# Attention, dense MLP and routed experts: the gates move out of the token rows into an array of their own

### What does this kernel compute?

```python
def _moe2_ref(x, expert_emb, tau, w1, w2):            # x: (2304, 512), 8 experts, w1 (8, 512, 1024), w2 (8, 1024, 512)
    xn = x / (np.linalg.norm(x, axis=-1, keepdims=True) + 1e-06)
    en = expert_emb / (np.linalg.norm(expert_emb, axis=-1, keepdims=True) + 1e-06)
    logits = xn @ en.T / tau
    expert_idx = np.argmax(logits, axis=1)
    logits_shift = logits - logits.max(-1, keepdims=True)
    probs = np.exp(logits_shift)
    probs /= probs.sum(-1, keepdims=True) + 1e-09
    gate_w = probs[np.arange(N), expert_idx]
    out = np.zeros((N, D), dtype=np.float32)
    for e in range(E):
        mask = expert_idx == e
        h = np.maximum(x[mask] @ w1[e], 0.0)
        out[mask] = gate_w[mask, None] * (h @ w2[e])
    return out

def reference(**kwargs):
    attn_out = _attn_ref(**attn_kwargs)    # 4 x 8 heads, 576 positions, head size 64, causal window of 128, softmax
    B, H, S, D = attn_out.shape
    x = np.ascontiguousarray(attn_out.transpose(0, 2, 1, 3)).reshape(B * S, H * D)    # 2304 tokens x 512
    x = _moe_ref(x=x, **moe_kwargs)        # h = x @ w_in (512 x 2048); (h * clip(h + 3, 0, 6) / 6) @ w_out
    return _moe2_ref(x=x, **moe2_kwargs)
```

### What was edited?

The scratch rows shrink from 513 words to 512, and the gates get a scratch array of their own with 16 words a token, all 16 holding the same gate. VectorE writes the 16 copies into SBUF, and the two stores take them from there. Each of the 25 tiles of the expert stage gets a second indirect DMA (`fetch_gate`) that gathers its gates by the same list of tokens. GpSimd no longer waits for the gates' stores before it gathers rows; it waits for the first store only ahead of the gate gathers of tiles 0 and 1, which stand behind the first `split_x`, and for the second only ahead of those of tiles 2, 3 and 4, which stand together behind the first `put`. The row gather of tile 4 moves ahead of that `put`. A row gather waits for the transposes that read its buffer and no longer for ScalarE's copies. ScalarE's copy of the gates out of the gathered rows is dropped, and `take_rows` waits for the gate gather. The lists of tokens get four buffers where there were two.

```diff
--- before.py
+++ after.py
@@ -52,7 +52,7 @@
         eng.wait_ge(sem, count)
 
 
-def _program(nc, q, k, v, w_in, w_out, emb, tau, w1, w2, y_dram, en_dram, out):
+def _program(nc, q, k, v, w_in, w_out, emb, tau, w1, w2, y_dram, gate_dram, en_dram, out):
 
 
 
@@ -95,8 +95,7 @@
     EARLY_TILES, HOTS, AHEAD, LAST_WHOLE = NT - 2, 8, 2, 5
 
     PLACED = {4: (0, 3), 5: (3, 4), 6: (4, 7), 8: (7, 10), 9: (10, 13), 10: (13, NT - 2)}
-    PAD = 8
-    W = DM + 1
+    PAD, GW = 8, 16
 
     NC, RAWS = 4, 5
     PIECES = 2 * NC * E
@@ -280,24 +279,28 @@
         less_star, star_step_to, skip, jump = part(1), part(1), part(1), part(1)
         count_i, ntile_i, ntile, room = part(1, dt=I32), part(1, dt=I32), part(1, dt=BF16), part(1)
         tile_col, tile_expert, expert_end = part(ST, dt=I32), part(ST, dt=I32), part(E, dt=I32)
-        gates = part(ST)
+        gates = part(4 * GW)
 
         rel_i, far, rel = en[:, 0, 0:TB].bitcast(I32), en[:, 0, TB:2 * TB], en[:, 1, 0:TB]
         emb_rows, emb_sq = en[0:E, 3, :], en[0:E, 2, :]
-        zero_row = y[0:1, :, :].rearrange("p a n -> p (a n)")[:, 0:W]
+        zero_row = y[0:1, 0, :]
 
         w_raw = [en[:, (4 + i) % E, :] for i in range(WR)]
         flat = en[:].rearrange("p e d -> p (e d)")
-        x = [flat[:, i * W:(i + 1) * W] for i in range(2)]
-        xr, hid, hr = flat[:, 2 * W:2 * W + DM], flat[:, 2 * W + DM:2 * W + DM + FE], flat[:, 2 * W + DM + FE:2 * W + DM + 2 * FE]
-        ids, scatter_f, scatter_ids_all = (flat[:, 2 * W + DM + 2 * FE + i * COLS:2 * W + DM + 2 * FE + (i + 1) * COLS]
+        x = [flat[:, i * DM:(i + 1) * DM] for i in range(2)]
+        xr, hid, hr = flat[:, 2 * DM:3 * DM], flat[:, 3 * DM:3 * DM + FE], flat[:, 3 * DM + FE:3 * DM + 2 * FE]
+        ids, scatter_f, scatter_ids_all = (flat[:, 3 * DM + 2 * FE + i * COLS:3 * DM + 2 * FE + (i + 1) * COLS]
                                            for i in range(3))
         ids, scatter_ids_all = ids.bitcast(U32), scatter_ids_all.bitcast(U32)
+
+        gate_rows = [a.rearrange("p (t a) -> p t a", a=GW) for a in (dot_junk[:].bitcast(F32)[:, 0:EARLY_TILES * GW],
+                                                                     flat[:, E * DM - (NT - EARLY_TILES) * GW:E * DM])]
+        assert 3 * DM + 2 * FE + 3 * COLS + (NT - EARLY_TILES) * GW <= E * DM
         out_rows = [y[:, i, :] for i in range(2)]
         xeh, xel = xh[:, 0, 0:DM], xl[:, 0, 0:DM]
 
         hh, hl = ([a[:, 1:KC, :].rearrange("p a n -> p (a n)")[:, i * FE:(i + 1) * FE] for i in range(2)] for a in (xh, xl))
-        gather_ids, scatter_ids = sb("gather_ids", [P, 2], U32), sb("scatter_ids", [P, 2], U32)
+        gather_ids, scatter_ids = sb("gather_ids", [P, 4], U32), sb("scatter_ids", [P, 2], U32)
 
         ps_s = [bank(f"ps_s{i}") for i in range(2)]
 
@@ -379,7 +382,7 @@
         dve_sum, dve_delta, dve_first_col = sem("dve_sums"), sem("dve_jump"), sem("dve_first_columns")
         dve_star, dve_order, dve_number, dve_upto, dve_early, dve_diff = (sem(n) for n in (
             "dve_first_expert", "dve_order", "dve_numbers", "dve_upto", "dve_first_ids", "dve_logit_less_top"))
-        dve_den, dve_gate, st_gate = sem("dve_gate_den"), sem("dve_gate"), sem("st_gate")
+        dve_den, dve_gate, st_gate = sem("dve_gate_den"), sem("dve_gate"), [sem(f"st_gate{i}") for i in range(2)]
         dve_cnt, dve_nt, pe_end, dve_past, pe_table = (sem(n) for n in (
             "dve_count", "dve_tiles", "pe_ends", "dve_past", "pe_table"))
         dve_tab, dve_ids, dve_sc = sem("dve_table"), sem("dve_ids"), sem("dve_scatter_ids")
@@ -388,6 +391,7 @@
         w1_split, w2_split = loop_sem("w1_split"), loop_sem("w2_split")
         pool_i, pool_si = sem("pool_gather_ids"), sem("pool_scatter_ids")
         ld_x = [sem(f"ld_x{i}") for i in range(2)]
+        ld_gate = [sem(f"ld_gate{i}") for i in range(4)]
         pe_x, act_xh2, act_x, pool_x = sem("pe_xT"), sem("act_xT_hi"), sem("act_xT"), sem("pool_xT_lo")
         pe_up, pe_down = loop_sem("pe_up"), loop_sem("pe_out")
         act_r, pe_hT, act_hh, pool_hl = sem("act_relu"), sem("pe_hidT"), sem("act_hidT"), sem("pool_hidT_lo")
@@ -442,8 +446,8 @@
             return range(min(ALONE + 2 * m, W_PIECES), min(ALONE + 2 * m + 1, W_PIECES))
 
         def store_gates(eng, t0, t1):
-            eng.dma_start(y_dram[1 + t0 * P:1 + t1 * P, DM:DM + 1].rearrange("(t p) a -> p (t a)", p=P),
-                          gate_tok[:, t0:t1], allow_slow_non_contiguous=True).then_inc(st_gate, 16)
+            eng.dma_start(gate_dram[1 + t0 * P:1 + t1 * P, :].rearrange("(t p) a -> p t a", p=P),
+                          gate_rows[t0 > 0]).then_inc(st_gate[t0 > 0], 16)
 
         LAST = FC * (NBLK - 1)
 
@@ -483,7 +487,7 @@
             def store_y(blk):
                 for e in ev_y:
                     sp.wait_ge(e, blk + 1)
-                sp.dma_start(y_dram[1 + blk * TB:1 + (blk + 1) * TB, 0:DM].rearrange("(t p) d -> p t d", p=P),
+                sp.dma_start(y_dram[1 + blk * TB:1 + (blk + 1) * TB, :].rearrange("(t p) d -> p t d", p=P),
                              y[:]).then_inc(st_y, 16)
 
             def stores(it):
@@ -526,6 +530,7 @@
                 if it == FIRST - 1:
                     sp.wait_ge(pool_z, 3)
                     sp.dma_start(y_dram[0:1, :], zero_row).then_inc(st_zero, 16)
+                    sp.dma_start(gate_dram[0:1, :], zero_row[:, 0:GW]).then_inc(st_zero, 16)
                 if it == 3:
                     load_v(2)
                 if it == 1:
@@ -657,19 +662,31 @@
                     return pool.value_load(first_col[0:1, t:t + 1], min_val=0, max_val=COLS - 1)
                 return pool.value_load(tile_col[0:1, t:t + 1], min_val=0, max_val=COLS - 1)
 
+            def ids_of(t):
+                return gather_ids[:, t % 4:t % 4 + 1]
+
             def fetch(t):
                 s = t % 2
                 if t >= 2:
 
-                    pool.wait_ge(act_x, t - 1)
+                    pool.wait_ge(pe_x, t - 1)
                     pool.wait_ge(ld_x[s], 16 * (t // 2))
-                pool.tensor_copy(gather_ids[:, s:s + 1], ids[:, bass.ds(column(t), 1)]).then_inc(pool_i, 1)
+                    reach(pool, ld_gate[t % 4], 16 * (t // 4))
+                pool.tensor_copy(ids_of(t), ids[:, bass.ds(column(t), 1)]).then_inc(pool_i, 1)
                 pool.wait_ge(pool_i, t + 1)
 
                 n = EARLY_TILES * P if t < AHEAD else TOK
                 pool.indirect_dma_start(x[s], None, y_dram[0:1 + n, :],
-                                        bass.IndirectOffsetOnAxis(ap=gather_ids[:, s:s + 1], axis=0),
+                                        bass.IndirectOffsetOnAxis(ap=ids_of(t), axis=0),
                                         bounds_check=n, oob_is_err=False).then_inc(ld_x[s], 16)
+
+            def fetch_gate(t):
+                if t >= 4:
+                    pool.wait_ge(act_y, t - 3)
+                n = EARLY_TILES * P if t < AHEAD else TOK
+                pool.indirect_dma_start(gates[:, t % 4 * GW:(t % 4 + 1) * GW], None, gate_dram[0:1 + n, :],
+                                        bass.IndirectOffsetOnAxis(ap=ids_of(t), axis=0),
+                                        bounds_check=n, oob_is_err=False).then_inc(ld_gate[t % 4], 16)
 
             def split_x(t):
                 pool.wait_ge(act_x, t + 1)
@@ -693,31 +710,37 @@
 
             pool.wait_ge(dve_first_col, 1)
             pool.wait_ge(dve_early, 1)
-            pool.wait_ge(st_zero, 16)
+            pool.wait_ge(st_zero, 32)
             pool.wait_ge(st_y, 16 * (NBLK - 1))
-            pool.wait_ge(st_gate, 16)
             fetch(0)
             fetch(1)
             split_x(0)
+            pool.wait_ge(st_gate[0], 16)
+            fetch_gate(0)
+            fetch_gate(1)
             split_x(1)
             split_h(0)
 
             pool.wait_ge(dve_tab, 1)
             pool.wait_ge(dve_ids, 1)
             pool.wait_ge(st_y, 16 * NBLK)
-            pool.wait_ge(st_gate, 32)
             fetch(2)
             split_h(1)
             fetch(3)
             pool.wait_ge(dve_sc, 3)
             split_x(2)
+            fetch(4)
             put(0)
-            fetch(4)
+            pool.wait_ge(st_gate[1], 16)
+            fetch_gate(2)
+            fetch_gate(3)
+            fetch_gate(4)
             for t in range(AHEAD, ST):
                 if t + 1 < ST:
                     split_x(t + 1)
                 if t + 3 < ST:
                     fetch(t + 3)
+                    fetch_gate(t + 3)
                 split_h(t)
                 put(t - 1)
             put(ST - 1)
@@ -1206,7 +1229,7 @@
                 if blk == NBLK:
                     act.wait_ge(pe_yT, 2)
                 if blk == 1:
-                    act.wait_ge(st_zero, 16)
+                    act.wait_ge(st_zero, 32)
                 act.copy(y[:, 0, :], ps_y[0][:]).then_inc(ev_y[0], 1)
 
             def split_high(m):
@@ -1222,11 +1245,9 @@
                 act.wait_ge(pe_x, t + 1)
```

(20 more changed lines are left out.)

### Where does the old version spend its time?

One profiled execution on the slowest core, in us unless ns is written; L12 is line 12 of the kernel. 1 busy time (PEld: TensorE's weight loads), 2 busy tenths in 40 slices (PEclk: granted clock), 3 DMA queues, 4 the chain that ended last, 5 costly groups with the idle time before them and its releaser, 6 DMA issues.

```text
span 836.5 us, 19127 instructions
## 1 busy us (share of the span) xinstructions
PE 818.6 (98%) x6809; PEld 696.1 (83%) x6809; DVE 478.7 (57%) x1469; ACT 398.7 (48%) x1057; POOL 243.6 (29%) x261
## 2 busy tenths in 40 slices
PE   7999999999999999999999998999999999999996
PEld 5888888888888888888888887777888888888885
DVE  8755575665766656756565576676554434555000
ACT  5675555545455445554554335544344343434342
POOL 5992000000000000000000102286666566666432
PEclk9999999999999999999999999999999999999999
DMA  8764211102112111121100025475455544442100
GB/s 245 216 199 152 77 52 58 33 15 76 52 42 67 33 40 51 53 75 36 35 10 2 27 88 140 146 257 165 137 165 163 175 150 141 150 147 91 44 20 11
DMA packets 54429, 80.21 MB, mean 96 GB/s; under 512 B 11752, under 2 KB 28136, under 8 KB 54210
## 3 DMA queue, kind: packets, MB, share of 16 engines
q1 hardware_dynamic: 47986, 67.57, 26.6%
q0 software_dynamic: 4000, 11.29, 4.1%
q10 hardware_dynamic: 2352, 0.14, 0.3%
HBM read 69.51 MB, written 11.30 MB: 97 GB/s over the span
## 4 chain that ended last, share of the span: by engine, by line
PE 90%; DMA 3%; DVE 3%; issue 1%; POOL 1%; ACT 1%; POOLq 0%; SPq 0%; DVEq 0%; ACTq 0%
PE ps_h L860 24%; PE ps_y L877 22%; PE ps_h L1018 16%; PE ps_s L1048 15%; PE ps_out L805 4%; PE ps_s L763 3%; PE ps_y L1043 2%; DMA en_all<-y_scratch,gather_ids 1%; DMA y_scratch<-gate_tok 1%; PE ps_s L782 1%; PE ps_s L788 1%; DVE arena L1408 1%; PE ps_s L785 1%; PE ps_out L969 1%; PE ps_out L1048 0%
## 5 line engine op out<-in xcount | busy, mean ns | idle before, releaser
L860 PE MATMUL ps_h<-x_hi,win_hi 128*128 128x256 f32 x576 | 165.6, 295 | 0.1
L860 PE MATMUL ps_h<-x_lo,win_hi 128*128 128x256 f32 x576 | 158.5, 283 | 0.0
L860 PE MATMUL ps_h<-x_hi,win_lo 128*128 128x256 f32 x576 | 158.3, 283 | 0.0
L1179 ACT CAST gated_hi<-gated 128x256 fp32r<-128x256 f32 x144 | 58.7, 407 | 137.0 <-PE ps_y L877 94.8
L1452 DVE TENSOR_TENSOR gated_lo<-gated,gated_hi 128x256 fp32r<-128x256 f32 x144 | 65.4, 454 | 100.6 <-ACT gated_hi L1179 100.6
L860 PEld LDWEIGHTS ps_h<-x_hi,win_hi 128*128 128x128 f32 x576 | 107.8, 190 | 8.4 <-issue 2.7
L877 PE MATMUL ps_y<-wout_hi,gated_hi 128*128 128x512 f32 x288 | 114.3, 397 | 0.0
L877 PE MATMUL ps_y<-wout_hi,gated_lo 128*128 128x512 f32 x288 | 114.0, 396 | 0.0
L636 POOL MEMSET arena<- 128x64 bf16 x2 | 0.2, 152 | 390.1 <-DVE x_lo L1426 390.1
L877 PE MATMUL ps_y<-wout_lo,gated_hi 128*128 128x512 f32 x288 | 112.4, 390 | 0.0
L860 PEld LDWEIGHTS ps_h<-x_hi,win_lo 128*128 128x128 f32 x576 | 107.9, 191 | 2.3
(11 more groups left out here) (246 smaller groups left out, 1535.4 us busy)
## 6 DMA issues: line engine op xcount, KB each, us to landing
arena<-in_moe_w SPq DMA_DIRECT2D x64, 512.0 KB, 4.7
arena<-in_v SPq DMA_DIRECT2D x40, 128.0 KB, 3.2
y_scratch<-y_sb SPq DMA_DIRECT2D x9, 512.0 KB, 4.1
en_all<-in_moe_w_in SPq DMA_DIRECT2D x16, 256.0 KB, 3.8
arena<-in_v SPq DMA_DIRECT2D x16, 256.0 KB, 3.2
en_all<-in_moe_w_out SPq DMA_DIRECT2D x16, 256.0 KB, 3.5
arena<-in_q SPq DMA_DIRECT2D x31, 128.0 KB, 2.5
arena<-in_k SPq DMA_DIRECT2D x31, 128.0 KB, 3.0
```

The costliest lines, as they stand in the source:

```text
L860: last = pe.matmul(ps_h[m % 2][:, 0:TB], a[:, c, w], r[:, c, x], start=n == 0, stop=n == 3 * KC - 1)
L1179: act.copy(gh[m % 2][:], gate[:]).then_inc(act_gh, 1)
```

### How long did it take before?

| | before |
|---|---|
| median of 3 executions | 834.78 us (834.6 to 836.44) |
| profiled execution | 838.33 us |
| its span | 836.5 us |
| TensorE busy | 818.6 us, 98% of the span |
| VectorE busy | 478.7 us, 57% |
| ScalarE busy | 398.7 us, 48% |
| GpSimd busy | 243.6 us, 29% |
| chain that ended last: TensorE | 90% |
| chain that ended last: gather of the rows, store of the gates | 1% and 1% |
| HBM traffic | 69.51 MB read, 11.30 MB written |

### What was expected?

TensorE was taken to bound the kernel; -5.8 us of waits and slow clock, +2.7 us for tile 3's wait and +0.5 us for the first gather gave -2.6 us, so 832.2 us, range 829.3 to 836.3 us.

### Did it help?

Run time stayed within half a per cent, up by 0.45%.

| | before | after |
|---|---|---|
| median | 835.12 us (834.6 to 836.67, 6 executions) | 839.47 us (838.88 to 839.61, 6 executions) |
| ratio | | 1.0045, 95% interval 1.003 to 1.006 |
| profiled execution, its span | 838.33 us, 836.5 us | 839.55 us, 837.8 us |
| TensorE busy | 818.6 us | 820.9 us |
| VectorE busy | 478.7 us | 496.1 us |

The change made the kernel slower by 0.45%, 4.35 us. It shows as only 1.3 us between the two profiled spans, and that is a first hint: the profiled execution of before took 3.2 us more than the median of its kernel.

What follows compares the result with a forecast made beforehand.

Steps and rivals of the forecast that it cites:

- three gathers ahead of tile 3's low part: On GpSimd, gate gathers of tiles 2, 3 and 4 delay tile 3's low part; TensorE waits about 2.7 us.
- a gain of 5.8 us: Start of the expert stage and tile 4: 3.44 us idling, 1.7 us slow clock and a 0.64 us wait go.
- The gain at the start: TensorE ahead of tile 0: 3.44 us of idling goes, and with it most of the slow clock, 1.7 us.
- The wait of 0.64 us for tile 4's rows: Tile 4's row gather moves ahead of a scatter, which should take away TensorE's later wait of 0.64 us.
- The 0.5 us that I added for a slower first gather: First gather, sharing the DMA engines with the gates' store: 0.5 us added to the time.
- The mechanism at the start: Tile 0's gather starts at the token list, 507.99 us; transposes could start at 515.5 us, before TensorE runs dry at 516.6 us.
- the three gate gathers 3.5 us: On GpSimd ahead of tile 3's low part: three gathers at 1.06 us and a little between them, 3.5 us.
- the 0.76 us by which it was early before: Slack of tile 3's low part: ended at 562.08 us, taken by TensorE at 562.84 us.
- the case for slower: Three gathers take 6.5 us, TensorE waits 5.7 us for tile 3, clock falls, 1.7 us; about 836.9 us; slower 0.19.
- Later tiles: Expert stage after the first tiles: gate gathers, one a tile, should fit into GpSimd's idle time.

### Why was the prediction wrong?

The forecast was 832.2 us, 2.6 us faster, and 839.47 us was measured. It named the mechanism of the loss, three gathers ahead of tile 3's low part, as a cost of 2.7 us to be set against a gain of 5.8 us. Hardly any of the gain was there, and the cost was more than twice as large: 6.55 us.

**The main cause.** The three gate gathers of tiles 2, 3 and 4 stand on GpSimd directly ahead of the subtraction that makes tile 3's low part. GpSimd is behind at that point, as it works almost without a pause from the start of tile 2's gather, and TensorE waits for it for 4.31 us; it then runs at half clock for a time that costs 2.2 us more. With all gate gathers from tile 2 on moved behind later subtractions, and nothing else changed, the wait was 0.31 us, the clock did not fall, and the kernel took 833.57 us in place of 839.47, which is slightly faster than before (ratio 0.9985, 95% interval 0.9975 to 0.9995).

**The gain at the start: the step that failed first.** I took 3.44 us of idling and 1.7 us of slow clock as the gain from the one profiled execution of before, and it is not the usual one: 838.33 us, where the median is 835.12. A second profile of the same program took 833.84 us, idled for 0.57 us ahead of tile 0 and kept the full clock there. The gates' store landed in 10.15 us where the first had 11.62, and the gather behind it in 3.85 us where the first had 5.25: together that is the 2.87 us less of idling. In the first profile the granted clock also fell behind the wait, which cost 1.6 us: from tile 0's first transposes to those of its hidden rows it took 12.11 us there and 10.51 us in the second. Against that second profile the changed kernel gained 0.26 us at the start, not 5.1. The table before the forecast held the sign of this, 838.33 beside 834.78, and the sum should have been scaled to it. The wait of 0.64 us for tile 4's rows did go, but it was 0.20 us in the second profile. How the early wait is spread over the other executions of before (833.5 to 837.04 us, 21 of them) no trace shows; what the change gains once the gate gathers stand late, 0.95 us by the medians (834.52 against 833.57), suggests that it is mostly short. The 0.5 us that I added for a slower first gather cost nothing: it took 4.6 us to land and TensorE did not wait for it.

**The mechanism at the start.** The forecast has the gather of tile 0's rows start as soon as the token list is there, because GpSimd no longer waits for the gates' store. It did start then, and tile 0's transposes followed the MLP without an idle time. But in this kernel the dropped wait was not needed for it. With 64 bytes a token the store lands in 5.9 to 6.9 us, in the changed kernel and in the three kernels made from it, and that is 0.04 to 1.0 us before the token list is written. With the wait put back into the kernel with late gate gathers the time was 833.16 us against 833.57 without it. The wider store alone is enough. Whether the dropped wait alone would be, with the narrow store, was not run; that store landed 3.15 us after the list was written in the second profile of before.

The Trainium skill, "DMA: Bandwidth & Descriptors", section Specifications, says that transfers under 512 B are done as a read, a change and a write. Both forms of this store are under it, with 4 and 64 bytes, and the traces set them apart: 10.15 and 11.62 us against 5.9 to 6.9 us.

**The gathers on GpSimd.** I gave the three gate gathers 3.5 us; they took 4.0 us, three of 1.0 us, each with 0.3 us ahead of it in which nothing shows. This term was short by 0.5 us. They ran at their fast speed while VectorE stood still as well (0.00 us busy from 558.9 to 563.2 us). A row gather in the same trace at 552.15 us, beside a working VectorE, held GpSimd for 1.97 us. The Trainium skill, "SBUF — State Buffer", section "SBUF: two separate sides", says that VectorE in a mode with two ports locks GpSimd out of writing DMA descriptors; this pair of numbers agrees with it, though the trace does not name VectorE's mode.

**What was missed on GpSimd.** Its subtractions became slower, which the forecast put at nothing. A pair of them takes 2.53 us where it took 2.15 before, and the one of a low part 1.30 us in the median where it took 1.10. The stretch from the copy of tile 2's token list to the end of tile 3's low part grew from 19.9 to 24.9 us, of which the gathers are 4.0; the other 1.0 us goes with the slower subtractions. The change had moved their operands in SBUF by two words as the rows lost their 513th word. With two unused words in front of them the pair took 2.15 us again, and the wait fell from 4.31 to 3.34 us. Wait and slack then close: tile 3's low part comes 5.0 us later, less the 0.76 us by which it was early before, is 4.3 us.

**The clock.** The sum put nothing for a slow clock behind the new wait; I had it only in the case for slower, at 1.7 us. The granted clock fell to 0.50 (1.2 GHz) before the wait of 4.31 us was over and stayed there for the first 4.2 us of work; 8 products took 3.78 us in place of 1.97. From tile 2 to tile 3 the changed kernel takes 6.55 us more than the second profile of before, 4.31 us of waiting and 2.2 us of slow clock.

**The sum as it was.** Against the second profile of before: -0.26 us at the start, +0.15 us in tile 1, +6.55 us in tile 3, and from there the same 12.0 us a tile to the last. That is 6.5 us at the last tile (823.85 against 817.33 us). From the end of the last scatter on GpSimd to the end of the span it then took 3.2 us in place of 4.0, and the spans differ by 5.7 us. The medians differ by 4.35 us, as most executions of before are somewhat slower than the 833.84 us of that profile. The case for slower that I gave beside the forecast had this course, with a wait of 5.7 us and the slow clock behind it. It ended at 836.9 us because it still counted on the gain of 5.8 us, and even that lay above the range that I gave, 829.3 to 836.3 us.

**Later tiles.** That one gate gather a tile fits into GpSimd's idle time was right: 12.0 us a tile in both kernels, with GpSimd busy for 285.6 us in place of 243.6 and VectorE for 496.1 in place of 478.7. The gathers are not all of it: with the two unused words put in, GpSimd was busy for 270.1 us and VectorE for 482.3, so the moved operands account for over a third of GpSimd's growth and for most of VectorE's.

### What carries over to other kernels?

Work that is moved to an engine with much idle time on the average costs the full wait if it stands, even once, ahead of a result whose slack is under its length: look for the tightest deadline in the ramp of a stage, not for the mean of the steady part, and put the new work behind it. Before a wait in a profile is counted as a gain, compare the profiled execution's own time with the median; if it is longer by as much as the wait and its slow clock, part of them belongs to that execution alone. And when a small store or an operand's layout is changed along with the order, each can carry the effect, so test them apart.

### What did the runs show of the hardware?

- The speed of GpSimd's subtraction of 128 x 512 float32 changed with where an operand starts in SBUF: with ScalarE's copy at word 1024 of its buffer it takes 1.30 us in the median of 25, at word 1026 it takes 1.11 us, with the other operand and the output unmoved. Which rule of addresses stands behind it was not tested.
- An indirect gather of 128 rows holds GpSimd for about as long with 64 bytes a row (1.00 us beside an idle VectorE) as with 2 KB a row (1.04 us), so the bytes of a row hardly matter to that engine. Other numbers of rows were not tried. Gathers in a row come 1.3 us apart.
- Storing 2048 single words from SBUF, one a token, took 10.15 and 11.62 us to land; 2048 runs of 16 words, 16 times the bytes, took 5.9 to 6.9 us.
- In the expert stage, the three profiles with a wait of TensorE over 3 us (3.44, 4.31 and 3.34 us) show half the granted clock near its end or behind it, and waits of 0.57 us and less left it at 1.00. The length of a wait alone does not decide it: all six profiles open with a wait of 3.2 us for the keys, and the clock was 1.00 through the 6 us behind it in every one.
